# Attention outputs in two groups of matmuls, matmuls on zeros at the start, and another order of the first block's last two steps

**Trace summary.** The page is one execution under the profiler, slowest core; times in us unless marked ns, Lnnn a source line. Parts: engine busy times, 40 slices in busy tenths (PEclk is TensorE's granted clock), DMA queues, the critical chain, the costliest instruction groups (busy, mean ns, idle before and its releaser), DMA issues.

```text
span 613.0 us, 9713 instructions
## 1 busy us (share of the span) xinstructions
PE 597.9 (98%) x3464; PEld 482.9 (79%) x3464; DVE 409.8 (67%) x660; ACT 300.4 (49%) x661; POOL 291.8 (48%) x244
## 2 busy tenths in 40 slices
PE   5999999999999999999999999999999999999996
PEld 4678777777777777788888888888888888888884
DVE  6836555645554555374554599888689888599884
ACT  5923343323333343121111577766587766687662
POOL 4598465000000000014444688876488667587662
PEclk9999999999999999999999999999999999999999
DMA  7574352110211100202333200000100000100002
GB/s 252 178 261 122 111 166 80 52 50 0 66 43 42 35 18 19 68 5 102 101 104 103 69 0 1 1 1 2 54 14 0 0 0 0 68 1 1 1 0 72
DMA packets 24990, 34.72 MB, mean 57 GB/s; under 512 B 1904, under 2 KB 16752, under 8 KB 24944
## 3 DMA queue, kind: packets, MB, share of 16 engines
q1 hardware_dynamic: 24656, 33.87, 17.0%
q10 hardware_dynamic: 288, 0.26, 0.1%
HBM read 30.98 MB, written 3.15 MB: 56 GB/s over the span
## 4 chain that ended last, share of the span: by engine, by line
PE 94%; DVE 2%; ACT 1%; DMA 1%; issue 1%; POOL 1%; POOLq 0%; DVEq 0%; ACTq 0%
PE ps_h L684 32%; PE ps_y L717 22%; PE ps_y L719 20%; PE ps_o L684 5%; PE ps_s L684 5%; PE ps_o L580 2%; PE ps_o L588 2%; PE ps_w L545 2%; DMA nn_i<-in_reach 1%; PE ps_h L631 1%; PE ps_o L569 0%; PE ps_o L570 0%; PE ps_o L568 0%; DVE ps_y L1067 0%; PE ps_y L545 0%
## 5 line engine op out<-in xcount | busy, mean ns | idle before, releaser
L684 PE MATMUL ps_h<-xy_hi,win_hi 128*128 128x512 f32 (+1 forms) x280 | 111.6, 399 | 0.0
L1346 POOL TENSOR_TENSOR win_lo<-stage,win_hi 128x1024 fp32r<-128x1024 f32 x8 | 19.2, 2406 | 192.0 <-DVE win_hi L1134 192.0
L684 PE MATMUL ps_h<-xy_lo,win_hi 128*128 128x512 f32 (+1 forms) x280 | 109.3, 390 | 0.0
L684 PE MATMUL ps_h<-xy_hi,win_lo 128*128 128x512 f32 (+1 forms) x280 | 109.3, 390 | 0.0
L1353 POOL TENSOR_TENSOR denom<-denom,q_abs 128x512 f32<-128x512 f32 x48 | 62.6, 1304 | 62.6 <-ACT denom L885 62.6
L1158 DVE RECIPROCAL ps_h<-denom 128x512 f32<-128x512 f32 x24 | 80.6, 3360 | 17.1 <-POOL denom L1353 16.6
L865 ACT ACTIVATE g_hi<-g 128x512 fp32r<-128x512 f32 x48 | 30.3, 632 | 102.6 <-PE ps_y L717 61.8
L717 PE MATMUL ps_y<-g_hi,wout_hi 128*128 128x512 f32 x192 | 77.5, 404 | 0.3 <-ACT g_hi L865 0.3
L1142 DVE TENSOR_SCALAR g<-ps_h,alpha_sb 128x512 f32<-128x512 f32 x48 | 36.0, 751 | 61.3 <-PE ps_h L684 58.1
L717 PE MATMUL ps_y<-g_hi,wout_lo 128*128 128x512 f32 x192 | 75.1, 391 | 0.0
L719 PE MATMUL ps_y<-wout_hi,g_hi 128*128 128x512 f32 x192 | 74.8, 390 | 0.0
(11 more groups left out here) (158 smaller groups left out, 1165.4 us busy)
## 6 DMA issues: line engine op xcount, KB each, us to landing
keys<-in_qk SPq DMA_DIRECT2D x20, 360.0 KB, 4.4
vv<-in_vt SPq DMA_DIRECT2D x20, 256.0 KB, 2.9
stage<-in_w_in SPq DMA_DIRECT2D x8, 512.0 KB, 3.5
stage<-in_w_out SPq DMA_DIRECT2D x8, 512.0 KB, 3.8
out<-xy_raw SPq DMA_DIRECT2D x11, 256.0 KB, 2.2
xy_raw<-in_w_in SPq DMA_DIRECT2D x4, 512.0 KB, 5.8
xy_raw<-in_w_out SPq DMA_DIRECT2D x4, 512.0 KB, 6.5
xy_raw_lo<-in_w_in SPq DMA_DIRECT2D x4, 512.0 KB, 4.8
```

Source lines behind the costliest of these rows:

```text
L684: mm = pe.matmul(place, w[:, kc, cut], x[:, blk, kc, :], start=(kc == 0 and n == 0), stop=(kc == KC - 1 and n == 2))
L1346: pool.tensor_tensor(lo, raw, rounded, ALU.subtract).then_inc(w_ready, 1)
```

**Old kernel.**

| what | before |
|---|---|
| median time of three runs | 615.45 us |
| profiled execution, its own time | 614.76 us |
| span of the profile | 613.0 us |
| TensorE (PE) matmuls busy | 597.9 us (98%) |
| VectorE (DVE) busy | 409.8 us (67%) |
| ScalarE (ACT) busy | 300.4 us (49%) |
| GpSimd (POOL) busy | 291.8 us (48%) |
| TensorE's share of the chain that ended last | 94% |
| granted TensorE clock over the span | 0.999 of full |

**Task.**

```python
scores = scale * q @ k^T                       # 2 batches x 8 heads x 768 positions x 64
keep = first n_global (8) keys, or the last n_local (96) positions up to the own one
a = softmax(where(keep, scores - slope[head] * dist, -1e9))
x = (a @ v), heads side by side                # 1536 tokens x 512
h = x @ w_in1;  x = (max(h, 0) + alpha * min(h, 0)) @ w_out1          # 512 -> 2048 -> 512
h = x @ w_in2;  x = (P(h) / (Q(h) + 1e-6)) @ w_out2                   # P cubic, Q quadratic in |h|
```

**Change tried.** The output matmuls of one step are put in two groups: first the 104-row ones of both pairs, then all 64-row ones. The accumulation flags follow that order. VectorE clears a tile of zeros first of all, and TensorE multiplies it ten times ahead of the first scores and five times behind the second ones, into a PSUM tile that is not in use. In the last two steps of the first block VectorE, not ScalarE, copies the second pair's transposed probabilities, and TensorE does the outputs of step 6 ahead of the transposes of step 7.

```diff
@@ attend_double
                         mm = pe.matmul(place[DH * h:DH * h + DH, p * P:(p + 1) * P], vv[rows, 0, cols],
-                                       turned[p][rows, h * P:(h + 1) * P], start=True, stop=alone(ab, d))
-                    if alone(ab, d):
-                        continue
+                                       turned[p][rows, h * P:(h + 1) * P], start=alone(ab, d) or p == 0, stop=alone(ab, d))
+                if alone(ab, d):
+                    return mm
+                for p in range(2):
                     for a in range(2):
                         for h in range(2):
...
                             mm = pe.matmul(place[DH * h:DH * h + DH, p * P + half:p * P + half + EDGE], vv[rows, 1, at:at + DH],
-                                           turned[p][rows, 2 * P + half:2 * P + half + EDGE], start=False, stop=(a == 1))
+                                           turned[p][rows, 2 * P + half:2 * P + half + EDGE], start=False, stop=(p == 1 and a == 1))
                 return mm
+
+            def busy(n):
+                for _ in range(n):
+                    pe.matmul(ps_s[:, :], zeros[:, 0:P], zeros[:, :], start=True, stop=True)
...
@@ TensorE, first_turn_prob and first_attend
-                    if d >= 1:
+                    if d == DOUBLES - 1 and p == 1:
+                        pe.wait_ge(second_probT_ready, 1)
+                    elif d >= 1:
                         pe.wait_ge(probT_ready, i - 1)
...
                 pe.wait_ge(probT_ready, 2 * d + 2)
+                if d >= DOUBLES - 2:
+                    pe.wait_ge(second_probT_ready, d - DOUBLES + 3)
...
@@ TensorE, order
+            pe.wait_ge(zeros_ready, 1)
+            busy(10)
             for what, d in in_turn((("score", 1), ("attend", -2), ("turn_prob", -1))):
                 if d < DOUBLES - 2 or what == "score":
                     first_steps[what](d)
+                if what == "score" and d == 1:
+                    busy(5)
             first_turn_prob(DOUBLES - 2)
+            first_attend(DOUBLES - 2)
             first_turn_prob(DOUBLES - 1)
-            first_attend(DOUBLES - 2)
             first_attend(DOUBLES - 1)
...
@@ ScalarE, first_turn_prob
-                for i in (2 * d, 2 * d + 1):
+                both = d < DOUBLES - 2
+                for i in (2 * d, 2 * d + 1) if both else (2 * d,):
                     act.wait_ge(prob_turned, i + 1)
-                    act.activation(first_probT(i)[:, cut], first_t(i)[:, cut], ACT.Copy).then_inc(probT_ready, 1)
+                    act.activation(first_probT(i)[:, cut], first_t(i)[:, cut], ACT.Copy).then_inc(probT_ready, 1 if both else 2)
...
@@ VectorE
             def first_distances():
+                dve.memset(zeros[:, :], 0.0).then_inc(zeros_ready, 1)
...
+            def first_second_turn(d):
+                i, cut = 2 * d + 1, slice(0, turned_width(0, d))
+                dve.wait_ge(attended, 2 * d - 2)
+                dve.wait_ge(prob_turned, i + 1)
+                dve.tensor_copy(first_probT(i)[:, cut], first_t(i)[:, cut]).then_inc(second_probT_ready, 1)
...
-            for what, d in in_turn((("shift", 0), ("inverse", -1), ("attend", -3), ("norm", -1))):
-                first_steps[what](d)
+            for what, d in in_turn((("shift", 0), ("second_turn", -2), ("inverse", -1), ("attend", -3), ("norm", -1))):
+                if what != "second_turn" or d >= DOUBLES - 2:
+                    first_steps[what](d)
```

More of the change, by code:

```diff
@@ L149, in build_program @@
             g1 = sb("g1", [P, TOK], F32, first)
+            zeros = sb("zeros", [P, TOK], BF16, first)
         with ExitStack() as second:
@@ L239, in build_program @@
         zeroed = sem("zeroed")
+        zeros_ready = sem("zeros_ready")
         setup = sem("setup")
@@ L252, in build_program @@
         probT_ready = sem("probT_ready")
+        second_probT_ready = sem("second_probT_ready")
         attended = sem("attended")
@@ L626, in first_hidden @@
                     pe.wait_ge(w_ready, hidden_piece(order1, m))
-                    pe.wait_ge(probT_ready, STEPS - 1 + m)
+                    if m == 0:
+                        pe.wait_ge(probT_ready, STEPS)
+                    else:
+                        pe.wait_ge(second_probT_ready, 2)
                 cut = slice(m * P, (m + 1) * P)
@@ L1186, in _ @@
             steps = dict(score=score, norm=norm, attend=attend)
-            first_steps = dict(shift=first_shift, inverse=first_inverse, attend=first_attend, norm=first_normalised)
+            first_steps = dict(shift=first_shift, inverse=first_inverse, attend=first_attend, norm=first_normalised,
+                               second_turn=first_second_turn)
             later_distances()
-            for what, d in in_turn((("shift", 0), ("inverse", -1), ("attend", -3), ("norm", -1))):
-                first_steps[what](d)
+            for what, d in in_turn((("shift", 0), ("second_turn", -2), ("inverse", -1), ("attend", -3), ("norm", -1))):
+                if what != "second_turn" or d >= DOUBLES - 2:
+                    first_steps[what](d)
             dve.wait_ge(consts_in, 32)
```

**After the run.** Faster: a run takes 0.96% less time than it did.

The median is 609.64 us in four runs (609.39 to 609.68), against 615.38 us before in four (615.19 to 616.07). The ratio is 0.9904, with a 95% interval of 0.9887 to 0.9921: 5.7 us or nearly 1.0% faster, where 4.4 us were forecast. The median lies at the very bottom of the stated range (609.5 to 613.2), and the ratio applied to the median before gives 609.5 us: the direction was right and the forecast gain too small by a quarter.

What follows compares the result with a forecast made beforehand. TensorE was taken to bound the second and third blocks; 3.5 us there, 0.7 us in the first block and 0.2 us from the matmuls on zeros made 4.4 us together: predicted 611.0 us, range 609.5 to 613.2.

Steps and rivals of the forecast that it cites:

- the size of the step's gain: Output steps of the second and third blocks: grouping saves 0.15 to 0.31 us each, taken as 0.25; 14 steps make 3.5 us.
- The first block's gain: First block: six output steps shrink too, but with ScalarE and VectorE nearly full there only 0.7 us was counted.
- The last two steps: End of the first block: copies (0.87 us in a row) run on two engines, but last transposes lose cover; counted as nothing.
- The matmuls on zeros: Idle TensorE filled with matmuls on zeros: quicker scores can give back VectorE's 0.25 us wait; 0.2 us counted.
- The strongest way to a slower kernel: Output steps: 0.15 us belongs to other weights' loads, and last step's copies are exposed, 0.9 us: 616.3 us; slower: chance 0.04.

**Why the prediction was right in direction and short in size.**

**The main cause.** The change is faster because it takes turns between matmul shapes away from TensorE, the engine that bounds the kernel. A turn is a change of the weights' shape between 104x64 (outputs), 64x64 (outputs and scores) and those of 128 rows and over 64 columns (transposes and the first layer), and each turn saved gave back 0.14 to 0.15 us. Grouping the outputs removes two turns in each of 20 output steps: 1.50 us a step became 1.20. With the grouping alone the kernel took 609.02 us against 615.12 on the same chip, as much as the whole change gains (609.64 against 615.38). With the 64-row matmuls of both pairs between the 104-row ones of the first pair and those of the second, which saves one turn in ten steps and none in the other ten, the kernel took 613.69 us; its steps shrank to 1.35 us, and where scores follow these took longer by as much, as the count of turns says. Moving the 64-row matmuls next to the sums to which they add left the time at 609.04 us, so the wait isn't for the sums.

The Trainium skill has a rule that fits: the page TensorEngine Tiling (Array Packing), section Key Properties, says that changing the tiling mode, and not just the tile, drains TensorE. The traces agree as far as they go: at each turn the first weight load starts with its own matmul (18.57 and 18.58 us) instead of ahead of it, and the turn costs 0.14 to 0.15 us; the mode itself is in no row.

**The step that failed: the size of the step's gain.** The prediction worked out 0.15 us per turn from two rows, with two turns fewer per step, and then took 0.25 us a step instead of 2 x 0.15 = 0.30. It held 0.15 us for sure and the rest for open, as if the 64-row stretch might not gain; no row spoke for that discount, and the stretch gained the same (0.38 and 0.38 us became 0.61). In the second and third blocks that makes 14 x 0.30 = 4.2 us where 3.5 were forecast; from the first matmul of the first layer to the end, the change's profile is 4.06 us shorter (607.7 - 33.12 = 574.58 us, against 613.0 - 34.36 = 578.64).

**The first block's gain was undersized most.** The prediction cut six shorter steps to 0.7 us because ScalarE and VectorE are nearly full there. That step failed: from the scores of the block's third step (d = 2 in the code) to the first matmul of the first layer, the grouping alone took the block from 24.98 to 23.12 us, 1.86 us and so all of 6 x 0.30. Busy shares near full did not make those engines the limit. Before, ScalarE still had an idle gap of about 0.2 us in each step in which it waited for TensorE's outputs, and VectorE's cycle was 2.7 to 2.8 us against TensorE's 3.05.

**The last two steps cost time, where the prediction counted nothing.** It named the mechanism: the last transposes no longer have an output step behind them that hides their copies. It set this off against the parallel copies and got zero. The whole change took 23.85 us for the stretch in which the kernel with the same grouping and the old last two steps took 23.12: a loss of 0.73 us. The trace of the change has two waits of 0.77 us, one before the outputs of each of the last two steps, where the other kernel has one, for the last probabilities. Each is a copy with nothing beside it on TensorE: VectorE's copy of 0.56 us starts 0.1 us behind the step's last transpose, and the outputs start 0.1 us behind the copy. VectorE's copy also stands ahead of its work on the last probabilities, but that held nothing up in this trace: the last transposes start right behind the outputs of the step before, at 30.29 us, with no wait. No run has the new order and the split copies apart.

**The matmuls on zeros gave nothing that lasts, where the prediction counted 0.2 us.** They do quicken the scores: those of the third step took 0.82 us in both kernels with zeros and 1.40 in all four without. VectorE's work on these scores then starts 1.27 us behind their start instead of 1.61. But its work on the next step's starts 4.34 to 4.35 us behind in all of them, and with zeros and without, the stretch from these scores to the first layer is 23.12 us. Ahead of that stretch it stays open whether the zeros help: from the landing of the sizes to VectorE's first softmax instruction, three kernels without zeros needed 0.1 to 0.4 us more than the two with them, while the kernel before needed no more.

**The strongest way to a slower kernel** was that the 0.15 us belonged to the loads of other weights, not to the change of shape, and that the copies of the last step were exposed, with 616.3 us. The first half is refuted: all arrangements load the same weights, and an output step took 1.50, 1.35 or 1.20 us in four, three or two stretches. The second half came true in the main, as 0.73 us.

Added up on the profiles: 4.06 us in the later blocks, 1.86 - 0.73 = 1.13 us in the first, and 0.11 us from an earlier start that goes with the load of the sizes landing sooner, make the 5.3 us by which the span fell. The medians fell by 5.7 us. That the forecast of 4.4 us came so near is partly luck: the loss in the last two steps, counted as nothing, hid most of what the first block gained beyond its 0.7 us.

**What to carry to other kernels.**

On a TensorE-bound path, count the turns between shapes of the weights tile, at the borders to the operations before and after too, and order independent matmuls so that equal shapes stand together; here a turn was worth 0.15 us and a cycle of six could do with four. Look at the starts to see which shapes differ: from 128x104 to 128x128 weights was no turn. When a row prices such a turn, multiply it by the count and leave it at that, unless a wait in the trace says why less should arrive. Before a copy is moved to a free engine, look at what hides it: with two output steps behind the last transposes TensorE went through them without a wait, and with none it waited 0.77 us for a copy of 0.56.

**What was not expected of the hardware.**

A turn isn't counted by the rows in use alone: with three stretches, going from 104x64 output matmuls to transposes with weights of 128x104 cost as much as going from 104 to 64 rows, about 0.15 us, while 128x104 to 128x128 cost nothing. No run takes rows and columns apart. And at the start the same 24 score matmuls took 1.40 us in the four kernels without matmuls on zeros and 0.82 us in the two with them, though the profile's granted clock reads 1.00, the full 2.4 GHz, from 5 to 15 us before and after; TensorE had been idle for 5.7 us before its first matmul in the kernel before, and busy on zeros from 1.27 us in the change.
